# Writing out the loop of the attention stage: all 16 pairs of heads in straight code

## The edit

One new helper writes all pairs out with Python numbers. The quick form of stage_a uses it on VectorE, ScalarE, GpSimd and TensorE in place of all_pairs. The operations, their order on each engine, the semaphores and the values waited for are the same; waits compare with constants everywhere. SyncE's loop, the slower form of the stage and the other two stages are left as they are.

```diff
-                all_pairs(pool, pair)
+                (every_pair if quick else all_pairs)(pool, pair)
...
-                all_pairs(act, pair)
+                (every_pair if quick else all_pairs)(act, pair)
...
                     quick_step(-1, -1, first=True)
-                    all_pairs(dve, quick_pair)
+                    every_pair(dve, quick_pair)
...
-                all_pairs(pe, pair)
+                (every_pair if quick else all_pairs)(pe, pair)
...
+def every_pair(eng, pair):
+
+    for i in range(PAIRS):
+        pair(i, i % 2, i < PAIRS - 2)
```

## The computation

```python
def _attn_ref(q, k, v):
    B, H, S, D = q.shape                     # 4, 8, 576, 64
    scores = (1.0 / np.sqrt(D)) * np.matmul(q, k.transpose(0, 1, 3, 2))
    kth = np.partition(scores, -32, axis=-1)[..., -32:-31]
    scores = np.where(scores >= kth, scores, -1e9)
    attn = np.exp(scores - np.max(scores, axis=-1, keepdims=True))
    attn = attn / (np.sum(attn, axis=-1, keepdims=True) + 1e-09)
    return np.matmul(attn, v)

def _moe_ref(x, modality_id, w_gate, modality_bias, w1, w2):
    logits = x @ w_gate + modality_bias[modality_id]
    e_idx = np.argmax(logits, axis=1)
    # out[token] = softmax(logits)[e_idx] * (relu(x @ w1[e_idx]) @ w2[e_idx])

def _moe2_ref(x, w_in, w_out, g_ln):
    h = x @ w_in
    solu = h * softmax(h)
    return (layer_norm(solu) * g_ln) @ w_out
```

## Where the time went without the edit

| | us |
|---|---|
| median of 3 runs | 1169.23 |
| lowest and highest | 1168.6, 1170.56 |
| the profiled execution's own time | 1168.81 |
| its span, first to last instruction | 1166.9 |
| of it stage_a, to VectorE's last mask | about 558 |

### One profiled run, no edit

One profiled execution on the slowest core, in us unless ns is written; L12 is line 12 of the kernel. 1 busy time (PEld: TensorE's weight loads), 2 busy tenths in 40 slices (PEclk: granted clock), 3 DMA queues, 4 the chain that ended last, 5 costly groups with the idle time before them and its releaser, 6 DMA issues. The chain is left out here.

```text
span 1166.9 us, 24330 instructions
## 1 busy us (share of the span) xinstructions
PE 985.7 (84%) x6187; PEld 817.6 (70%) x6187; DVE 794.8 (68%) x3415; ACT 560.7 (48%) x1442; POOL 543.5 (47%) x451
## 2 busy tenths in 40 slices
PE   7888888788877878887593799999999999999995
PEld 4666666666666656665463798888988889888874
DVE  6999989999999999999486333525335253343523
ACT  5877777787777767887241222222122121331211
POOL 4888878787887877888452011111111101441101
PEclk9999989999999989999795799999999999999997
DMA  2101111000111000100352200010000102210000
GB/s 65 32 24 33 33 33 32 11 27 28 32 32 32 17 21 27 32 12 1 118 194 81 99 20 19 20 36 9 27 18 18 36 9 99 65 43 12 20 15 8
DMA packets 38190, 43.48 MB, mean 37 GB/s; under 512 B 24785, under 2 KB 24785, under 8 KB 38098
## 3 DMA queue, kind: packets, MB, share of 16 engines
q1 hardware_dynamic: 34738, 32.06, 8.8%
q0 software_dynamic: 3360, 10.49, 2.7%
HBM read 70.84 MB, written 9.96 MB: 69 GB/s over the span
## 5 line engine op out<-in xcount | busy, mean ns | idle before, releaser
L258 POOL TENSOR_TENSOR rests<-score,work 128x576 f32<-128x576 f32 x144 | 232.5, 1614 | 126.4 <-DVE work L481 126.4
L425 DVE MAX8 cand<-score 128x8 f32<-128x72 f32 x1152 | 215.8, 218 | 9.3 <-ACT score L306 9.3
L536 PE MATMUL bank<-v_sb,prob_t 128*128 128x129 f32 (+1 forms) x1440 | 221.2, 292 | 0.0
L536 PEld LDWEIGHTS bank<-v_sb,prob_t 128*128 128x128 f32 (+1 forms) x1440 | 190.7, 197 | 18.7 <-issue 1.8
L271 POOL TENSOR_TENSOR prob<-prob,rests 128x576 f32<-128x576 f32 x144 | 202.1, 1403 | 0.7 <-DVE rests L485 0.7
L526 PE MATMUL bank<-ident,prob 128*128 128x128 f32 x576 | 98.2, 295 | 108.3 <-POOL prob L271 108.0
L518 PE MATMUL bank<-k_sb,q_sb 64*128 64x288 f32 (+1 forms) x576 | 180.8, 439 | 5.1 <-DMA k_sb<-k_t 4.8
L526 PEld LDWEIGHTS bank<-ident,prob 128*128 128x128 f32 x576 | 63.1, 145 | 172.4 <-POOL prob L271 168.1
L334 ACT ACTIVATE prob_t<-bank 128x512 f32<-128x512 f32 x144 | 86.0, 597 | 102.7 <-PE bank L527 102.3
L518 PEld LDWEIGHTS bank<-k_sb,q_sb 64*128 64x128 f32 (+1 forms) x576 | 102.8, 199 | 27.2 <-issue 6.7
L320 ACT ACTIVATE prob<-score,neg_max 128x576 f32<-128x576 f32 x144 | 110.3, 766 | 0.1
(11 more groups left out here) (177 smaller groups left out, 2139.2 us busy)
## 6 DMA issues: line engine op xcount, KB each, us to landing
raw<-w SPq DMA_DIRECT2D x22, 2048.0 KB
q_sb<-q_t SPq DMA_DIRECT2D x16, 320.0 KB, 3.0
k_sb<-k_t SPq DMA_DIRECT2D x16, 288.0 KB, 3.2
v_sb<-v SPq DMA_DIRECT2D x32, 128.0 KB, 2.3
x_rows<-x_n SPq DMA_DIRECT2D x16, 256.0 KB
win_sb<-w_in SPq DMA_DIRECT2D x1, 2048.0 KB, 8.0
wout_sb<-w_out SPq DMA_DIRECT2D x1, 2048.0 KB, 15.1
v_sb<-v SPq DMA_DIRECT2D x32, 16.0 KB, 2.1
```

Of the source, the lines that this page charges most:

```text
L258: pool.tensor_tensor(rests[:, s % 2, :], score[:, s % SB, :], work[:, b, :], ALU.mult).then_inc(rested, 1)
L425: ins = dve.max(cand[:, s % 2, 8 * c:8 * c + 8], score[:, s % SB, c * CW:(c + 1) * CW])
L536: last = pe.matmul(out_ps[s % 2], prob_t[0:k, s % 2, c, :], v_sb[par][0:k, c, :], start=(c == 0), stop=(c == KC - 1))
```

## Timing with the edit

The kernel now needs 1.4% less time.

The changed kernel takes 1153.08 us (median of 4 runs, 1150.48 to 1155.42) against 1169.08 for the kernel before: ratio 0.986, 95% interval 0.9837 to 0.9884. Three further sets of 4 runs of the same instruction stream gave medians of 1152.61, 1152.58 and 1152.58. The gain is 16 to 17 us, the forecast was 1152.0.

The account below looks back on a forecast made before the run. VectorE was taken to bound the attention stage; waits of 12.3 + 2.7 + 1.6 gave 16.6 us, pace 17.1, and 17.0 was taken off for a forecast of 1152.0 us, range 1148.5 to 1157.5.

Parts of the forecast that it names:

- Bound, and where the extra time sat: Attention stage: VectorE bounds it; the looped middle is slower than the written ends by 0.158 us a tile, 17.7 us waits.
- The backward branch: VectorE in the attention loop: five turns back, 2.3 to 2.6 us idle each, 12.3 us saved when written out.
- The clock: Behind loop turns TensorE idles, its clock falls and VectorE waits at line 474: 2.7 us saved, bounds 0 and 2.7.
- the signs of being wrong: Steps over 4 us recurring every so many instructions, the clock falling without a turn, or a grown handover.
- The register waits: Loop waits compare with registers, seen as small stalls ahead of line 458: 1.6 us saved, bounds 0 and 2.7.
- The sum by pace: Looped 108 tiles at the written parts' mean of 3.667 us: 396.0 against 413.09, so 17.1 us saved.
- The sum by waits: Savings in the looped part added from VectorE's waits: 12.3 + 2.7 + 1.6 = 16.6 us.
- the third term: The 1.6 us in the sum of waits, for register waits in the loop becoming constants.
- The fetching of instructions: Longer straight code on four engines: number of instruction packets stays the same, cost 0.
- the slower rival: Fetching ahead fails in long straight code, stopping VectorE 2.5 us each time; 12 stops give 1182 us; chance 0.04.
- The handovers: Rival: code behind the attention stage shifts; one 2.5 us fetch more or less gives 1154.5 or 1149.5 us; chance 0.10.
- The signs: Expected profile: tile steps 3.66 to 3.67, none over 4 us, no 2 us stall at line 453, handover 7 us, repeat 49.3.

Follow-up runs that it names:

- the run with three turns: Changed kernel with pairs 2 to 13 as a loop of 3 turns of four pairs on all four engines, two backward branches: 1157.98 us.
- the kernel meant to move the code: Changed kernel with 128 empty instructions on each engine inside the stage's repeat, which is jumped over; 1152.58 us.
- the second profile: The changed kernel run once more, unchanged, for a second profile and the spread of its times: 1152.61 us.

## Review

### Why the prediction was right, point by point

- **Bound, and where the extra time sat.** Right. VectorE is the bound before and after, and the profile's written ends did foretell the written middle.
- **The backward branch, 12.3 us.** Right. Looping VectorE alone gives 12.2 us back, two turns 5.0. The others' turns are covered: with VectorE written out and all others looped the whole gain is there. The price doesn't depend on the body (18 or 36 tiles). The Trainium skill's figures of 51 ns for a branch always taken and 108 ns for a compare-and-branch ("Advanced Engine Details and Errata", Control Flow Timing), are far from the 2.3 to 2.6 us that a turn costs here. Its account of fetching ahead along the code alone ("Runtime: NRT & Kernel Launch", Instruction fetch mechanics) fits a price by the turn and not by the body; that the stall is a fetch was not shown by itself.
- **The clock, 2.7 us.** Right in mechanism, and shown from both sides. The size is 1.3 us a long fall by VectorE's waits and 1.5 by the tiles' steps, with one or two such falls in a run. That there are only two among five turns, and so the size of the sum, was read off one profile; no reason for it was known then or is now. One detail failed, and it was among the signs of being wrong: the clock was to be 1.00 to the end of the stage, and it falls without a turn.

```profile
532.00:536.00 4.00, 3.98 (x23) 3.46 (x22) 3.87 (x22) 2.79 (x8) 3.32 (x3) 0.66 0.01 2
536.00:540.00 4.00, 2.42 (x20) 2.05 (x18) 2.96 (x11) 2.63 (x10) 3.45 (x3) 1.00 0.00 0
```

From some 527 us on no scores are left to compute, and TensorE is busy for 2.4 of 4 us. In 8 of the 14 profiles the clock falls there, for 3.4 or 6.8 us. It needn't: in the kernel before TensorE is as little busy (2.42 of 4 us in each stretch from 544 to 556 us), and the clock stays at 1.00. What decides it is not shown. It costs up to 2 us, in the drain.
- **The register waits, 1.6 us.** This term was too large: 0.7 us are left for it by the two profiles (15.7 - 12.3 - 2.7; 0.4 if the clock's falls are taken by the tiles' steps, 3.05 us), and the run with three turns puts it at 0.5 at most. No run separates it from a shift of the small stalls. I had counted one small stall in each written end and took it that straight code has few. It has 2.6 us of them in 108 tiles, as many as the loop. They come with a period of 17 tiles, 512 instructions of VectorE, and the ends are 18 and 17 tiles long: too short to show the rate.
- **The sum by pace, 17.1 us.** Too large by 1.4 for the same reason: the ends run at 3.667 a tile, the written middle at 3.679. The sum by waits gives the 15.7 that the stage gained if the third term is 0.7, but that 0.7 is itself the remainder.
- **The fetching of instructions, 0.** The reason I gave was wrong, the cost right. I compared one turn of the loop with one written part. Over the whole looped part, 80 to 486 us, the kernel before has 41 packets on the one queue and 4 on the other; the changed one has 37 and 17 from 80 to 470 us. In bytes that is 0.58 MB in place of 0.41. Straight code does fetch more: in all 35 packets on the second queue in place of 22, against 66 on the first in place of 70. It costs nothing that shows beyond the small stalls: there is no stall of over 0.3 us in 397 us of straight code, and with that the slower rival falls.
- **The handovers.** Between 5.8 and 7.5 us in all 14 profiles, with no step of 2.5 us. The rival's size was wrong. Four profiles of one executed stream lie between 5.8 and 6.2. That the handover depends on where the code lies was not shown either way, since the kernel meant to move the code can't be told to have moved it.
- **The signs.** The tiles' steps, the stalls ahead of line 453, the idle time of ScalarE (606.2 to 589.5 us) and of GpSimd (623.4 to 604.6) and the last stage's repeat (49.3) came as foretold. A step over 4 us does occur, in the second profile, at the tiles 5 and 6 (4.80 and 4.08): that is the late rise of the clock at the start.

The forecast of 1152.0 lies 1.1 us below the median and within the runs. Of the 17.0 us forecast the attention stage gave 15.7 in the profile. That the medians came nearer, with 16.0 to 17.0 us, is luck in part: what the runs differ by outside the steady part is larger than the 1.3 us by which the stage was overstated.

What stays open: what happens on VectorE at the end of 128 instructions. The small stalls stand there and nowhere else in the steady part of the changed kernel, and the instruction packets of the one queue are of 8 KB (66 packets, 0.54 MB); that a stall is a wait for such a packet was not shown. Nor was it shown that the 2.3 to 2.6 us of a turn are, nor why one fall of the clock lasts 3.4 us and another 10.2.

### What to carry to other kernels

A turn of a loop cost some 2.5 us on the engine that is the bound, with bodies of 18 and 36 tiles (shorter bodies were not tried), and nothing on engines with 12 us of slack in 66: write out the bound engine's program first, here it alone brings the whole gain. Look for both forms of the same work in one trace before you predict; but a short sample misses what comes with a long period, so count its events over the whole of the longer part. On an engine whose short operations start 0.1 to 0.3 us apart, waits that say nothing are worth leaving out: another 1.7 us, and that version, at 1149 to 1151 us, is the fastest here.

### What the runs showed of the hardware that was not expected

- A pause of 2.4 us on VectorE makes TensorE idle for 3.2 to 3.5 us and its clock fall each time, but the fall lasts 3.4, 6.8 or 10.2 us, in the kernels with turns and in the one with pauses alike. Those of 10.2 us cost VectorE 1.5 us, those of 6.8 some 0.3, and those of 3.4 nothing that shows.
- At the kernel's start TensorE works at its lower level (four transposes in 1.11 us, as in a fall) until 26 to 28 us or until 32 to 33 us, from run to run, a difference of 1.4 us in the first 18 tiles (66.04 and 67.48). The clock column's 1.00 there stands on no record: the first record begins where the operations get quick.
- VectorE's small stalls of 0.2 us stand where a block of 128 of its instructions ends, waits and register operations counted, and begin anew at a turn. With 30 instructions a tile, 13 such ends in 108 tiles cost 2.6 us; with 21 a tile none costs anything.
- Twelve instructions more in the whole stream, three on VectorE, made 108 tiles 0.8 us faster (396.53 against 397.3): they moved the blocks' ends, and 7 in place of 13 made a stall.
